# Sums for the next batch on VectorE, another order before the first batch, finer waits and eight banks

**Trace summary.** The page is one execution under the profiler, slowest core; times in us unless marked ns, Lnnn a source line. Parts: engine busy times, 40 slices in busy tenths (PEclk is TensorE's granted clock), DMA queues, the critical chain, the costliest instruction groups (busy, mean ns, idle before and its releaser), DMA issues.

```text
span 735.4 us, 15786 instructions
## 1 busy us (share of the span) xinstructions
PE 698.2 (95%) x6600; PEld 651.0 (89%) x6600; DVE 476.2 (65%) x661; ACT 321.4 (44%) x474; POOL 207.6 (28%) x218
## 2 busy tenths in 40 slices
PE   4897999999999999999979998999989999899998
PEld 3776988888899889999977998989989899898998
DVE  3689456764547345483497669675896758967575
ACT  3477267876646456443534404134041340413400
POOL 1999101101010101047647261120601206022010
PEclk9999999999999999999989999999989999999999
DMA  9993256454514742459757595832947329482082
GB/s 338 317 315 141 86 181 218 140 176 135 192 37 144 227 137 73 152 183 401 273 192 312 215 363 185 266 123 78 317 160 260 122 80 312 159 284 100 3 304 86
DMA packets 55645, 143.17 MB, mean 195 GB/s; under 512 B 4896, under 2 KB 36384, under 8 KB 50976
## 3 DMA queue, kind: packets, MB, share of 16 engines
q1 hardware_dynamic: 44784, 85.15, 33.7%
q0 software_dynamic: 10800, 57.15, 22.1%
HBM read 109.38 MB, written 32.90 MB: 193 GB/s over the span
## 4 chain that ended last, share of the span: by engine, by line
PE 79%; DVE 7%; issue 5%; ACT 4%; DMA 3%; POOL 1%; DVEq 0%; ACTq 0%
PE ps L947 14%; PE ps L949 14%; PE ps L948 14%; PE ps L836 8%; PE ps L838 8%; PE ps L837 8%; PE ps L824 3%; PE ps L826 3%; PE ps L825 3%; DMA w_stage<-in_tok 2%; PE ps L798 2%; PE ps L774 2%; DMA a_qk<-in_qk 1%; DVE hu L1495 1%; PE ps L809 1%
## 5 line engine op out<-in xcount | busy, mean ns | idle before, releaser
L836 PE MATMUL ps<-tok_h,z_h 128*128 128x384 f32 x384 | 132.6, 345 | 4.2 <-DVE z_l L1175 3.8
L838 PE MATMUL ps<-tok_h,z_l 128*128 128x384 f32 x384 | 129.0, 336 | 0.0
L837 PE MATMUL ps<-tok_l,z_h 128*128 128x384 f32 x384 | 128.6, 335 | 0.0
L647 POOL TENSOR_TENSOR xT_l<-xT_f,xT_h 128x512 fp32r<-128x512 f32 x17 | 21.9, 1286 | 203.7 <-ACT xT_f L1588 203.7
L836 PEld LDWEIGHTS ps<-tok_h,z_h 128*128 128x128 f32 x384 | 72.1, 188 | 7.8 <-issue 4.6
L837 PEld LDWEIGHTS ps<-tok_l,z_h 128*128 128x128 f32 x384 | 72.2, 188 | 0.5
L838 PEld LDWEIGHTS ps<-tok_h,z_l 128*128 128x128 f32 x384 | 72.1, 188 | 0.0
L949 PE MATMUL ps<-ring_w,v_op_l 128*128 128x384 f32 x168 | 56.1, 334 | 0.0
L947 PE MATMUL ps<-ring_w,v_op_h 128*128 128x384 f32 x168 | 56.1, 334 | 0.0
L948 PE MATMUL ps<-ring_w,v_op_h 128*128 128x384 f32 x168 | 56.1, 334 | 0.0
L1843 ACT ACTIVATE x_op_h<-hu 128x768 fp32r<-128x768 f32 x16 | 13.5, 846 | 95.9 <-DVE hu L1495 95.9
(11 more groups left out here) (160 smaller groups left out, 1777.5 us busy)
## 6 DMA issues: line engine op xcount, KB each, us to landing
ring_w<-sg_dram POOLq DMA_DIRECT2D x28, 1152.0 KB, 6.3
a_qk<-in_qk SPq DMA_DIRECT2D x24, 768.0 KB, 5.1
a_v<-in_v SPq DMA_DIRECT2D x24, 520.0 KB, 5.3
ring_w<-ch_dram POOLq DMA_DIRECT2D x21, 512.0 KB, 5.5
ring_w<-wo_dram POOLq DMA_DIRECT2D x16, 512.0 KB, 4.7
sg_dram<-ring_w SPq DMA_DIRECT2D x21, 384.0 KB, 8.2
u_o<-xT_dram SPq DMA_DIRECT2D x32, 192.0 KB, 3.1
uT_dram<-u_o SPq DMA_DIRECT2D x32, 192.0 KB, 2.5
```

What stands on the lines that cost most here:

```text
L647: nc.gpsimd.tensor_tensor(xT_l[:, :, :], xT_f[:, :, :], hi(xT_h[:, :, :]), ALU.subtract)\
L836: nc.tensor.matmul(o, z_h[:, s, d], tk_h[:, w], start=(s == 0), stop=False)
L837: nc.tensor.matmul(o, z_h[:, s, d], tk_l[:, w], start=False, stop=False)
L838: last = nc.tensor.matmul(o, z_l[:, s, d], tk_h[:, w], start=False, stop=(s == 2 * TILES - 1))
```

**Old kernel.**

| | before |
|---|---|
| median of 3 runs | 739.68 us (739.41 to 740.37) |
| the profiled execution's own time | 737.18 us |
| its span | 735.4 us |
| PE busy | 698.2 us (95%) |
| PEld, weight loads | 651.0 us (89%) |
| DVE busy | 476.2 us (65%) |
| ACT busy | 321.4 us (44%) |
| POOL busy | 207.6 us (28%) |
| mean granted TensorE clock | 0.986 |
| PE's share of the chain that ended last | 79% |

**Computes.**

```python
x = attention(q, k, v, mem_k, mem_v)             # chunked, 8 heads, (4, 768, 512)
# second block
theta = x @ w_theta
y = einsum('ts,bsd->btd', w_tok_r, x * cos(theta)) + einsum('ts,bsd->btd', w_tok_i, x * sin(theta))
u = x + y
x2 = u + maximum(u @ w_ch, 0)                    # stage CH
# third block
h = gelu(x2 @ w_in)                              # 1024 columns: stage WU (gate half) and WV (value half)
v = layernorm(h[..., 512:]) * g_ln
v = einsum('ts,bsd->btd', w_sg, v) + b_sg        # stage SG
out = x2 + (h[..., :512] * v) @ w_out            # stage WO
```

**Patch.** It makes the next batch's sums of u on DVE, ahead of SG's first add, where POOL made them before between its weight loads. The load of the next u waits for the fourth sum and the fifth low part of v, no longer for the seventh low part. Before the first batch, the sums of the channel weights go to a place of their own, and the first two operands of u are rounded and split before those weights' sums and products, ahead of the table load for gelu. Operands of two quarters (`x_op`) are waited for quarter by quarter. WU and WO use eight banks each instead of four in turn.

```diff
-    ws = at("ws", [P, 4, WCH], F32, ZF_AT)
+    ws = at("ws", [P, 4, TH], F32, ZF_AT)
+    ws_aside = at("ws_aside", [P, 2, WCH], F32, BT_AT + 5 * 4 * 3 * TH)
-    U_BANKS = (4, 5, 6, 7)
-    O_BANKS = (0, 1, 6, 7)
+    U_BANKS = (4, 5, 6, 7, 0, 1, 2, 3)
+    O_BANKS = (0, 1, 6, 7, 2, 3, 4, 5)
@@ SP, batch: load of the next u
-                    sp.wait_ge(v_low, b * 7 + 7)
+                    sp.wait_ge(v_sum, b * 4 + 4)
+                    sp.wait_ge(v_low, b * 7 + 5)
@@ POOL, batch
                 load_sg(b, 5)
-                if not last:
-                    add_u(b + 1, 0)
                 load_sg(b, 6)
-                if not last:
-                    add_u(b + 1, 1)
...
                 if not last:
-                    add_u(b + 1, 2)
-                    add_u(b + 1, 3)
                     for i in range(7):
                         load_ch(b + 1, i)
@@ PE, batch
+                        pe.wait_ge(o_ready, b * REGIONS - (6, 2, 0, 4)[i])
...
-                    if i % 3 == 0:
-                        pe.wait_ge(x2_low, b * 4 + 2 * (t + 1))
+                            if i % 3 == 0 and j % 2 == 0:
+                                pe.wait_ge(x2_low, b * 4 + d + 1)
...
-                        pe.wait_ge(gd_low, b * 4 + 2 * (t + 1))
+                            if r % DC == 0 and j % 2 == 0:
+                                pe.wait_ge(gd_low, b * 4 + d + 1)
...
-                    if r >= DC:
-                        pe.wait_ge(o_ready, b * REGIONS + r - 3)
+                    if r % 2 == 0:
+                        pe.wait_ge(sg_added, b * 7 + (4, 3, 6, 7)[r // 2])
@@ DVE, before the first batch
+            low_u(0, 0)
+            low_u(0, 1)
             add_weights(3)
             take_u(NR - 3)
-            low_u(0, 0)
-            low_u(0, 1)
             take_u(NR - 2)
             for s in range(4):
-                add_first_u(s)
+                add_u(0, s, first=True)
@@ DVE, batch, ahead of SG's first add_up
+                if not last:
+                    for s in range(4):
+                        add_u(b + 1, s)
                 add_up(SG, gate_at, sg_copied, sg_added, 2, 1, C11, C21, None)
@@ ACT, before the first batch
-            for j in range(MADE):
+            for j in range(CH_MADE):
                 make_hi(j)
-            nc.scalar.activation(table_of[:, :], half_pi[:, :], ACT.Gelu_apprx_tanh)
...
-            act.wait_ge(made_low, MADE)
+            act.wait_ge(made_low, CH_MADE)
             high_u(0, 0)
             high_u(0, 1)
+            nc.scalar.activation(table_of[:, :], half_pi[:, :], ACT.Gelu_apprx_tanh)
+            for j in range(CH_MADE, MADE):
+                make_hi(j)
+            act.wait_ge(made_low, MADE)
```

More of the change, by code:

```diff
@@ L426, in made_from, with sum_of @@
             kind, k = (B_FROM if unit < 3 else A_FROM)[i]
-            return kind, k, (wq[:, (unit + 1) % 2, k, 0:SIZE[unit]] if kind == "q" else ws[:, k, 0:SIZE[unit]])
+            return kind, k, wq[:, (unit + 1) % 2, k, 0:SIZE[unit]] if kind == "q" else sum_of(unit, k)
+        def sum_of(unit, k):
+            if unit < 3:
+                return ws[:, k, :]
+            return w_stage[:, k, :] if k < 2 else ws_aside[:, k - 2, :]
         @block.sync
@@ L687, in _ @@
             low_rows(wu_h, wu_l, wu_f, wu_hi, wu_low)
[L689 to L703, removed]
             def power(b, i):
@@ L943, in _, with multiply @@
                         transpose_x(n)
-            def multiply(o, terms):
+            def multiply(o, terms, n):
                 for k, (sh, sl, mh, ml) in enumerate(terms):
@@ L948, in multiply @@
                     nc.tensor.matmul(o, sh, ml, start=False, stop=False)
-                    last = nc.tensor.matmul(o, sl, mh, start=False, stop=(k == len(terms) - 1))
+                    last = nc.tensor.matmul(o, sl, mh, start=False, stop=(k == n - 1))
                 return last
@@ L965, in token_terms, with seven @@
                     yield op[0][:, k, d], op[1][:, k, d], h[:, w], l[:, w]
-            def seven(ready, terms, free):
+            def seven(ready, terms, n, free):
                 for i, p in enumerate(ORDER):
@@ L971, in seven @@
                     for m in range(2):
-                        last = multiply(ps[:, SEVEN_BANKS[i] + m, 0:TH], list(terms(i, m)))
+                        last = multiply(ps[:, SEVEN_BANKS[i] + m, 0:TH], terms(i, m), n)
                     last.then_inc(mm_done, 1)
@@ L997, in ch_free @@
                             pe.wait_ge(xT_split, NT)
-                seven(ch_ready, lambda i, m: small_terms(CH_PLACE[i], u_op[i], m), ch_free)
+                seven(ch_ready, lambda i, m: small_terms(CH_PLACE[i], u_op[i], m), 2, ch_free)
                 if first:
@@ L1004, in batch, with v_terms @@
                     t, q = i // 3, slice((i % 3) * P, (i % 3 + 1) * P)
-                    if i % 3 == 0:
-                        pe.wait_ge(x2_low, b * 4 + 2 * (t + 1))
[L1009 to L1014, removed]
+                    def v_terms():
+                        for j in range(DC):
+                            d = 2 * t + j // 2
+                            if i % 3 == 0 and j % 2 == 0:
+                                pe.wait_ge(x2_low, b * 4 + d + 1)
+                            k = 2 * DONE[d][0] + j % 2
+                            yield x_op[d][0][:, j % 2, q], x_op[d][1][:, j % 2, q], wv_h[:, k, :], wv_l[:, k, :]
+                    if i % 2 == 0:
+                        pe.wait_ge(ch_added, b * 7 + (3, 4, 6)[i // 2])
+                    multiply(ps[:, V_BANKS[i], :], v_terms(), DC).then_inc(mm_done, 1)
                 if first:
@@ L1019, in batch, with u_terms @@
                     t, f = r // FC, r % FC
-                    if 2 <= r < 4:
+                    if r < 2:
+                        pe.wait_ge(ch_added, b * 7 + 7)
+                    else:
                         pe.wait_ge(vg_ready, b * TILES + r - 1)
[L1023 to L1031, removed]
+                    def u_terms():
+                        for j in range(DC):
+                            d = 2 * t + j // 2
+                            k, w = 2 * DONE[d][0] + j % 2, slice(f * P, (f + 1) * P)
+                            yield wu_h[:, k, w], wu_l[:, k, w], x_op[d][0][:, j % 2, :], x_op[d][1][:, j % 2, :]
+                    multiply(ps[:, U_BANKS[r], 0:TH], u_terms(), DC).then_inc(mm_done, 1)
                 def sg_ready(i):
@@ L1040, in sg_free @@
                         pe.wait_ge(*((sg_copied, b + 1), (sg_added, b * 7 + 1), (sg_added, b * 7 + 2))[i - 4])
-                    elif i < 2:
-                        pe.wait_ge(vg_ready, b * TILES + 4 + 2 * i)
-                    else:
-                        pe.wait_ge(hu_ready, b * REGIONS + 2 * i + 2)
-                seven(sg_ready, lambda i, m: token_terms(SG_PLACE[i], v_op[i], m), sg_free)
+                    else:
+                        pe.wait_ge(hu_ready, b * REGIONS + (6, 8, 2, 4)[i])
+                seven(sg_ready, lambda i, m: token_terms(SG_PLACE[i], v_op[i], m), 3, sg_free)
                 for r in range(REGIONS):
@@ L1054, in batch, with o_terms @@
                             pe.wait_ge(wo_loaded[k], b * 16 + 16)
-                    if r % DC == 0:
-                        pe.wait_ge(gd_low, b * 4 + 2 * (t + 1))
-                    if r == 2:
-                        pe.wait_ge(sg_added, b * 7 + 3)
-                    if r >= DC:
-                        pe.wait_ge(o_ready, b * REGIONS + r - 3)
[L1062 to L1069, removed]
+                    if r % 2 == 0:
+                        pe.wait_ge(sg_added, b * 7 + (4, 3, 6, 7)[r // 2])
+                    def o_terms():
+                        for j in range(FC):
+                            d = 2 * t + j // 2
+                            if r % DC == 0 and j % 2 == 0:
+                                pe.wait_ge(gd_low, b * 4 + d + 1)
+                            k, w = 2 * DONE[d][0] + j % 2, slice(c * P, (c + 1) * P)
+                            yield (place_h(WO_PLACE[k], DM)[:, w], place_l(WO_PLACE[k], DM)[:, w],
+                                   x_op[d][0][:, j % 2, :], x_op[d][1][:, j % 2, :])
+                    multiply(ps[:, O_BANKS[r], 0:TH], o_terms(), FC).then_inc(mm_done, 1)
             batch(0, first=True)
@@ L1291, in add_weights @@
                 q = [wq[:, f, k, 0:n] for k in range(4)]
-                w = [ws[:, k, 0:n] for k in range(4)]
+                w = [sum_of(unit, k) for k in range(4)]
                 dve.wait_ge(wq_loaded[f], 16 * (unit // 2 + 1))
@@ L1296, in add_weights @@
                     dve.wait_ge(z_split, NT)
-                else:
-                    dve.wait_ge(made_low, 7 * unit)
+                elif unit < 3:
+                    dve.wait_ge(made_low, 7 * unit)
+                else:
+                    dve.wait_ge(tok_split, GATE - THETAS)
+                    dve.wait_ge(made_stored[5], stored_by(5, MADE))
                 done = 4 * unit
@@ L1324, in low_u, with add_u @@
```

(17 more changed lines are left out.)

**After the run.** New time over old: 0.9783, so faster.

The changed kernel takes 723.82 us (median of 4 runs, 722.86 to 724.66) against 739.84 us in the runs of the kernel before that stand beside them: a ratio of 0.9783, 95% interval 0.9766 to 0.9800, or 16.0 us less. The profiled execution took 724.22 us, with a span of 722.4 us.

The account below looks back on a forecast made before the run. From 330 us on TensorE was taken to bound the kernel. WO waits 8.1, clock dips 7.2 and the first batch's order 5 sum to 20.3 us, 739.7 to 719.4 us; predicted 719.5 us, between 714 and 727 us.

Parts of the forecast that it names:

- The order before the first batch: First batch: sums of u move forward about 5 us; of 5.2 us idle and 3.4 us dip, 5 us counted as gain.
- POOL slows DVE: While POOL makes a sum of u, DVE's two gate operations take 4.81 us; without it, in the last batch, 1.15 us.
- The waits at the start of WO: First three batches: TensorE's waits for DVE's second low part at WO go, 3 x 2.7 = 8.1 us.
- The dips of the clock behind them: After the WO waits: half-level clock dips go too, about 3 x 2.4 = 7.2 us by the second batch's row.
- The sums mostly fit in DVE's idle time: Ahead of SG's first add: four DVE sums, 3.8 us in all, should mostly fit where DVE stood idle for 8.18 us.
- The strongest way to the other side: u lands late, DVE holds SG's adds: some 5 us more in each of three batches, about 744 us; slower 0.04.
- Waiting by quarters and the eight banks: At WO: quarters give about another microsecond towards ending the wait; the banks' removed waits don't show in the profile, counted nothing.

**Why the prediction was right, and where a term was off.**

The main cause of the measured 16.0 us is that POOL's sums of the next u no longer run beside DVE. With only the sums moved to DVE and u loaded earlier, the kernel before took 727.87 us, ratio 0.9834, some 12 of the 16 us. The order before the first batch is the rest: with it alone undone the changed kernel took 727.96 us, 4.1 us more. With waiting quarter by quarter alone the kernel before took 738.21 us, ratio 0.9976.

- **POOL slows DVE: right.** The prediction said that DVE's two gate operations took 4.81 us because POOL made a sum beside them. After the change they take 1.15 us. With four subtractions on POOL that nobody reads, they take 4.81 us again, and the kernel takes 729.12 us, 5.3 us more.
- **The waits at the start of WO, 3 x 2.7 = 8.1 us: right.** They are gone; SG with the wait behind it is shorter by 2.72 + 2.59 + 2.58 = 7.9 us.
- **The dips of the clock behind them, 3 x 2.4 = 7.2 us: too large.** WO became shorter by 1.56, 2.79 and 1.30 us, together 5.65 us. I had taken the second batch's dip, the longest of the three, for all (and its row, which ends at 540 us, misses a part of it: the granted clock is 0.90 in the next 10 us). The mechanism held: before, the granted clock was 0.76 there over 10 us; after, it is 1.00.
- **The order before the first batch, 5 us: near, but partly by luck.** The prediction added 5.2 us of wait and 3.4 us of dip in the first CH to 8.6 us, and took 5 of them without working it out. The 8.6 count a part twice, since the clock fell while TensorE still waited (mean granted clock 0.74 during the wait); after the wait it was 0.66 over 6.02 us, 2.0 us of work, so wait and dip were 7.2 us together. Measured, CH of the first batch is 5.9 us shorter. WV is 2.9 us longer, as the prediction had said in kind: DVE works without a pause there, slowed by POOL's splitting of weights and of u, and delivers the second quarter late; TensorE waits 1.85 us and a dip of 1.7 us follows. Undoing the order alone makes the stretch from the first CH matmul to the end 5.1 us longer, because without it SG and WO of the first batch wait as well, 1.4 and 1.3 us.
- **The sums mostly fit in DVE's idle time: right.** In the second and third batch of the changed kernel about 1 us is left before SG's first add. In the first batch u lands 5.1 us after SG's first matmul and the add follows the last sum without a gap, yet the second low part is there 1.2 us before WO. The strongest way to the other side was that u lands late and DVE, working in order, holds SG's adds behind the sums. This happened when the sums were moved with the old load: in the first batch of the profiled execution u landed 10.0 us after SG's first matmul, and the wait of 2.7 us at WO stayed. With the earlier load it was gone, but the median was only 0.9 us lower (728.78 to 727.87 us), within the intervals of the two.
- **Waiting by quarters and the eight banks: not needed beside the sums, useful without them.** The prediction gave the quarters about a microsecond towards ending the wait at WO, and the banks nothing. With the sums on DVE and the earlier load alone, that wait was gone already, and the stretch from the first CH matmul to the end was 358.4 us; with waiting by quarters and eight banks added, and the old order before the first batch kept, 358.8 us. But with POOL's sums put back into the changed kernel, quarters and banks held SG and WO at 40.9 us a batch, against 42.8 to 44.3 us before and 42.4 us with the quarters alone. That kernel's median was 726.82 us (723.84 to 730.30 us), 3.0 us above the changed kernel's and not told from it by the times. It is one fault, for which the change has two remedies whose gains don't add up.

The sum was 20.3 us; the stretch that the change touches, from the first CH matmul to the end, became 17.2 us shorter (370.9 to 353.7 us). The terms that were mis-sized are the dips, by 1.6 us, and the order read up to the end of WU, 3.1 us against 5; some 0.5 us of small gains in the later batches' WV and the last WO go the other way. The timed difference is 16.0 us; the 1.2 us left are within what the unchanged part ahead of it varies (364.5 to 369.5 us over the profiles).

Beside two of the subtractions that nobody reads, DVE's two gate operations, each with two inputs in SBUF, grew by 3.66 us while POOL worked 3.65 us. By the Trainium skill, SBUF — State Buffer, section "Who interferes with whom", a DVE instruction with two SBUF inputs contends with a GpSimd instruction that reads SBUF, and the ports that they share are an exclusive lock. The trace agrees: DVE's operations grew by as much as POOL worked.

**What to carry to other kernels.**

An engine that looks idle enough to take some work (POOL was busy 28% of the span) can cost the engine beside it as much time as it works itself: compare the length of the same DVE instruction with and without POOL at work before moving elementwise work to POOL. Work taken into an in-order queue holds up the queue's next urgent instruction when its input comes late, so look at when the load lands: 5.1 us after SG's first matmul cost TensorE nothing here, 10.0 us, in the one execution that was profiled, cost the wait of 2.7 us. And where a wait is followed by a dip of the clock, count the clock's dip in each place by its own rows, not by one of them for all.

**What the runs showed of the hardware.**

DVE's adds from PSUM were not slowed by POOL. Timelines of DVE and POOL in the first CH of the kernel after:

```profile
378.95 1.83 DVE L1379 SCALAR_TENSOR_TENSOR x_f<-x_f,u_f 128x768 f32<-128x768 f32 x1
380.71 0.94 DVE L1371 TENSOR_TENSOR x_f<-ps,x_f 128x768 f32<-128x768 f32 x1
381.70 1.61 DVE L1307 TENSOR_TENSOR x_op_l<-x_f,x_op_h 128x768 fp32r<-128x768 f32 x1
...
378.13 1.84 POOL L695 TENSOR_TENSOR u_op_l<-sums,u_op_h 128x768 fp32r<-128x768 f32 x1 [0.90 <-DVE u_op_l L1307]
379.93 2.56 POOL L695 TENSOR_TENSOR u_op_l<-u_f,u_op_h 128x768 fp32r<-128x768 f32 x1
```

POOL works from 378.1 to 382.5 us. The two operations with both inputs in SBUF take 1.83 and 1.61 us where they take 0.96 alone; the add with one input in PSUM, between them, takes its usual 0.94 us. POOL is held up too: its second operation takes 2.56 us where the first, of the same size, takes 1.84, and its splits of 128x512 take 2.00 us beside DVE's first sums where they take 1.29 alone. The sums of u, while POOL made them, kept their 1.85 us.

Not each wait cost clock. Behind the waits of 2.73 us in the kernel before, matmuls of 384 columns started every 0.32 us, the half level (1.2 GHz) of the usual 0.17, for 3.2, 5.4 and 2.2 us in the three batches; behind waits of 1.2 to 1.6 us, as at WO with POOL's idle subtractions, they kept the full level (2.4 GHz):

```profile
537.01 0.52 PE L947 MATMUL ps<-x_op_h,ring_w 128*128 128x384 f32 x1
537.33 0.52 PE L948 MATMUL ps<-x_op_l,ring_w 128*128 128x384 f32 x1
```

```profile
533.28 0.44 PE L948 MATMUL ps<-x_op_h,ring_w 128*128 128x384 f32 x1 [1.30 <-DVE x_op_l L1321]
533.56 0.34 PE L949 MATMUL ps<-x_op_l,ring_w 128*128 128x384 f32 x1
533.73 0.34 PE L950 MATMUL ps<-x_op_h,ring_w 128*128 128x384 f32 x1
```

The first fence is the timeline of PE in the kernel before (second WO), the second that of the kernel with idle subtractions. Length alone doesn't decide. The wait of 1.85 us in the first WV of the kernel after brought a dip (granted clock 0.95 and 0.88 from 380 to 400 us); the same wait with POOL's sums put back brought none, nor did one of 1.98 us in the first WO with the quarters alone. The wait and the two windows around it with POOL's sums put back:

```profile
386.56 0.50 PE L956 MATMUL ps<-wv_h,x_op_h 128*128 128x512 f32 x1 [1.85 <-DVE x_op_l L1329]
```

```profile
380.00:390.00 10.00, 8.15 (x40) 6.84 (x40) 9.69 (x11) 3.84 (x7) 4.79 (x4) 1.00 0.97 396
390.00:400.00 10.00, 9.49 (x42) 7.52 (x41) 8.03 (x16) 4.98 (x9) 7.82 (x10) 1.00 0.54 201
```

The unchanged part ahead of the first CH took 367.5 to 369.5 us in seven profiles and 364.5 us in the profile of before. Those seven have a pause of TensorE in attention for which the profile names no releaser; first the timeline of PE in the kernel after, then in the kernel before:

```profile
38.05 0.67 PE L785 MATMUL ps<-a_v,a_pt 64*32 64x65 f32 x27 [3.17 <-issue]
```

```profile
34.62 0.45 PE L798 MATMUL ps<-a_v,a_pt 64*32 64x65 f32 x27 [0.41 <-issue]
```

The profiled execution of before was also 2.7 us under the median of its runs (737.18 against 739.84 us), so the pause is probably usual there too; what it is, no run here tells.
